# Other buffers for the first layer's weight blocks, and the bonus-r copies ahead of one activation chunk

### What does this kernel compute?

```python
for t in range(S):                       # B, H, S, D = 4, 8, 768, 48
    cur = np.einsum('bhd,bhe->bhde', u[None] * kt, vt)
    y[:, :, t] = np.einsum('bhd,bhde->bhe', rt, state + cur)
    state = wt[:, :, :, None] * state + np.einsum('bhd,bhe->bhde', kt, vt)
x = y.transpose(0, 2, 1, 3).reshape(B * S, H * D)      # 3072 x 384
h = x @ w_in                             # 384 x 2048
g = np.where(h > 0.0, h, np.exp(np.minimum(h, 0.0)) - 1.0)
x = g @ w_out                            # 2048 x 384
h = x @ w_in2
g = h * (1.0 / (1.0 + np.exp(-1.702 * h)))
out = g @ w_out2
```

### Which lines change?

It does four things. The six first weight blocks get other buffers: `expo`, `gate`, the two halves of arena slot 3 (`bonus`, which `bonus_k(1, 1)` writes later), `x2_sb` and `spare`; `y3` becomes a tensor of its own. Blocks 4 and 5 are now loaded by the sync queue in step 0 with the others, and copied and waited for earlier. `bonus_k(1, 1)` moves behind the first split and waits for four low parts. In every later step ScalarE does the four `bonus_r` copies before chunk 14 and the split, no longer behind them.

```diff
-        w1_raw = [x2_y3_flat[:, WF:2 * WF], gate_flat, expo_flat, x2_y3_flat[:, 0:WF], gate_flat, spare[:, :]]
-        w1_turns = [x2_y3_flat[:, 0:WF], spare[:, :], *bonus]
+        w1_raw = [expo_flat, gate_flat, *bonus, x2_flat[:, 0:WF], spare[:, :]]
...
+        def w1_place(f):
+
+            return f if f < NW1 else (4, 5, 2, 3)[(f - NW1) % TURNS]
...
-                for level, fs in ((1, (0, 1)), (2, (2,)), (3, (3,)), (5, (5,))):
+                for level, fs in ((1, (0, 1)), (2, (2,)), (3, (3,)), (4, (4,)), (5, (5,))):
                     sp.wait_ge(upd_first[0], level)
+                    if level == 2:
+                        sp.wait_ge(lev_first[1], 1)
...
                 for f in range(POOL_FIRST):
                     w1_low(f)
-                pool.wait_ge(wlo_done, POOL_FIRST)
-                pool.dma_start(w1_raw[4], weights1[4]).then_inc(w1_first[4], 16)
                 pool.wait_ge(y3c_first, 1)
...
                     whole(g, 13 + s)
                     y_copy(i, 0)
                     y_copy(i, 2)
-                    whole(g, 14 + s)
-                    split(g + 1, 1 - q)
                     if more:
                         for u in range(U):
                             bonus_r(i + 1, u)
+                    whole(g, 14 + s)
+                    split(g + 1, 1 - q)
...
-                for f in range(4):
+                for f in range(5):
                     w1_high(f)
...
-                for pair in range(2):
-                    bonus_k(1, pair)
+                bonus_k(1, 0)
+                w1_high(5)
                 act.wait_ge(y3_first, 2)
-                act.wait_ge(wlo_done, 1)
                 act.activation(*y3_first_view(0), ACT.Copy).then_inc(y3c_first, 1)
...
-                w1_high(4)
                 act.wait_ge(y_done, N_Y - 2)
...
                 first_split()
+                act.wait_ge(wlo_done, 4)
+                bonus_k(1, 1)
                 for u in range(U):
                     bonus_r(1, u)
-                w1_high(5)
                 act.wait_ge(wlo_done, 2)
                 whole(0, 0)
...
                 dve.wait_ge(y3_first, 2)
-                dve.wait_ge(wlo_done, 1)
                 dve.tensor_copy(*y3_first_view(1)).then_inc(y3d_first, 1)
```

More of the change, by code:

```diff
@@ L84, in build @@
         x_raw = sb("x_raw", [P, KT, T])
+        y3 = sb("y3", [P, 1, T])
         expo = sb("expo", [P, 2, T])
@@ L88, in build @@
         g_lo = sb("g_lo", [P, 4, T], F32R)
-        x2_y3 = sb("x2_y3", [P, KT + 1, T])
+        x2_sb = sb("x2_sb", [P, KT, T])
         table = sb("table", [P, 1])
@@ L108, in build @@
         diag = blocks[:, UT:3 * UT // 2]
-        x2_sb, y3 = x2_y3[:, 0:KT], x2_y3[:, KT:KT + 1]
         o_sb = [x_raw, x2_sb]
-        x2_flat = x2_sb.rearrange("p m n -> p (m n)")
-        x2_y3_flat = x2_y3[:].rearrange("p m n -> p (m n)")
+        x2_flat = x2_sb[:].rearrange("p m n -> p (m n)")
         gate_flat, expo_flat = gate[:].rearrange("p f n -> p (f n)"), expo[:].rearrange("p f n -> p (f n)")
         bonus = [arena[:, Q_AT[1] * UT + z * WF:Q_AT[1] * UT + (z + 1) * WF] for z in range(2)]
-        w1_raw = [x2_y3_flat[:, WF:2 * WF], gate_flat, expo_flat, x2_y3_flat[:, 0:WF], gate_flat, spare[:, :]]
-        w1_turns = [x2_y3_flat[:, 0:WF], spare[:, :], *bonus]
+        w1_raw = [expo_flat, gate_flat, *bonus, x2_flat[:, 0:WF], spare[:, :]]
         w2_raw = [kt[:, 0:WF], kt[:, WF:2 * WF]] + [blocks[:, z * WF:(z + 1) * WF] for z in range(3)]
         NW1, NW2 = len(w1_raw), len(w2_raw)
-        TURNS = len(w1_turns)
-        w1_raw += [w1_turns[(f - NW1) % TURNS] for f in range(NW1, NF)]
+        TURNS = NW1 - 2
         X, Y, Z = psum[:, 5, :], psum[:, 6, :], psum[:, 7, :]
@@ L333, in _ @@
                     first_pair(arena[:, WW * UT:(WW + 1) * UT], w_dram, pair, w_first)
-                for level, fs in ((1, (0, 1)), (2, (2,)), (3, (3,)), (5, (5,))):
+                for level, fs in ((1, (0, 1)), (2, (2,)), (3, (3,)), (4, (4,)), (5, (5,))):
                     sp.wait_ge(upd_first[0], level)
+                    if level == 2:
+                        sp.wait_ge(lev_first[1], 1)
                     for f in fs:
-                        sp.dma_start(w1_raw[f], weights1[f]).then_inc(w1_first[f], 16)
+                        sp.dma_start(w1_raw[w1_place(f)], weights1[f]).then_inc(w1_first[f], 16)
                     if level == 1:
@@ L379, in load @@
                 def load(f):
-                    pool.dma_start(w1_raw[f], weights1[f]).then_inc(w1_in[(f - NW1) % TURNS], 16)
+                    pool.dma_start(w1_raw[w1_place(f)], weights1[f]).then_inc(w1_in[w1_place(f) - 2], 16)
                 def fill_gaps(i):
@@ L394, in w1_low @@
                         low = pool.tensor_tensor(w_split[:, at + WF + z * n:at + WF + (z + 1) * n],
-                                                 w1_raw[f][:, z * n:(z + 1) * n],
+                                                 w1_raw[w1_place(f)][:, z * n:(z + 1) * n],
                                                  w_split[:, at + z * n:at + (z + 1) * n].bitcast(F32), ALU.subtract)
@@ L554, in w1_high @@
                     else:
-                        act.wait_ge(w1_in[(f - NW1) % TURNS], 16 * w1_turn(f))
-                    act.activation(w_split[:, 2 * f * WF:2 * f * WF + WF], w1_raw[f],
+                        act.wait_ge(w1_in[w1_place(f) - 2], 16 * w1_turn(f))
+                    act.activation(w_split[:, 2 * f * WF:2 * f * WF + WF], w1_raw[w1_place(f)],
                                    ACT.Copy).then_inc(whi_done, 1)
@@ L886, in w1_low @@
                     at = 2 * f * WF
-                    dve.tensor_tensor(w_split[:, at + WF:at + 2 * WF], w1_raw[f],
+                    dve.tensor_tensor(w_split[:, at + WF:at + 2 * WF], w1_raw[w1_place(f)],
                                       w_split[:, at:at + WF].bitcast(F32), ALU.subtract).then_inc(wlo_done, 1)
```

### What did one profiled run look like?

How to read it: one execution, slowest core, us unless ns; L and a number is a source line. 1 busy time by engine, 2 the same in 40 slices (tenths; PEclk the granted TensorE clock), 3 DMA queues, 4 the chain that set the end, 5 groups by cost and what they waited for, 6 DMA issues and landing times.

```text
span 972.8 us, 25407 instructions
## 1 busy us (share of the span) xinstructions
PE 926.9 (95%) x11104; PEld 900.5 (93%) x11104; DVE 542.1 (56%) x907; ACT 478.9 (49%) x922; POOL 67.4 (7%) x82
## 2 busy tenths in 40 slices
PE   4589999999999999999999999999999999999998
PEld 3479889989899899898999999999999999999998
DVE  8878586586675765865854443434434344334333
ACT  4556746637546557456365764333333333333332
POOL 1260000000000000000000641000000000000000
PEclk9789999999999999999999999999999999999999
DMA  5552211221302212112005520000000000000000
GB/s 169 122 155 75 57 51 27 56 52 27 88 20 54 77 26 57 51 26 57 27 3 190 206 65 1 25 1 25 0 24 0 24 0 16 9 0 25 1 25 25
DMA packets 15726, 47.15 MB, mean 48 GB/s; under 512 B 2864, under 2 KB 6832, under 8 KB 15632
## 3 DMA queue, kind: packets, MB, share of 16 engines
q1 hardware_dynamic: 13536, 40.45, 14.6%
q0 software_dynamic: 1616, 4.89, 1.8%
q10 hardware_dynamic: 480, 0.40, 0.2%
HBM read 35.70 MB, written 8.85 MB: 46 GB/s over the span
## 4 chain that ended last, share of the span: by engine, by line
PE 81%; DVE 7%; ACT 5%; issue 4%; DMA 2%; SPq 0%; POOL 0%; DVEq 0%; ACTq 0%; POOLq 0%
PE psum L1324 37%; PE psum L1337 36%; PE psum L1095 3%; DVE faded L825 1%; DVE gate L859 1%; DVE state L828 1%; DMA x_raw<-x_y 1%; PE psum L1056 1%; PE psum L1172 1%; ACT arena L443 1%; ACT arena L445 1%; PE psum L1137 1%; ACT expo L531 1%; DVE arena L746 1%; DVE arena L752 1%
## 5 line engine op out<-in xcount | busy, mean ns | idle before, releaser
L1324 PE MATMUL psum<-x_hi,w_split 128*128 128x384 f32 x1536 | 391.7, 336 | 0.0
L1337 PE MATMUL psum<-g_hi,w_split 128*128 128x384 f32 x1536 | 390.6, 335 | 0.0
L1324 PEld LDWEIGHTS psum<-x_hi,w_split 128*128 128x128 f32 x1536 | 278.7, 189 | 0.0
L1337 PEld LDWEIGHTS psum<-g_hi,w_split 128*128 128x128 f32 x1536 | 278.0, 188 | 0.0
L1324 PE MATMUL psum<-x_lo,w_split 128*128 128x384 f32 x768 | 261.7, 341 | 8.6 <-DVE x_lo L846 4.4
L1337 PE MATMUL psum<-g_lo,w_split 128*128 128x384 f32 x768 | 260.7, 339 | 2.1 <-issue 1.8
L540 ACT ACTIVATE g_hi<-gate 128x384 fp32r<-128x384 f32 x256 | 134.6, 526 | 185.9 <-DVE gate L859 103.1
L864 DVE TENSOR_TENSOR g_lo<-gate,g_hi 128x384 fp32r<-128x384 f32 x256 | 143.3, 560 | 126.1 <-ACT g_hi L540 126.0
L857 DVE TENSOR_TENSOR gate<-expo,psum 128x384 f32<-128x384 f32 x128 | 70.9, 554 | 160.0 <-ACT expo L536 160.0
L1324 PEld LDWEIGHTS psum<-x_lo,w_split 128*128 128x128 f32 x768 | 144.6, 188 | 12.3 <-issue 10.5
L1337 PEld LDWEIGHTS psum<-g_lo,w_split 128*128 128x128 f32 x768 | 144.4, 188 | 4.5 <-issue 2.6
(11 more groups left out here) (98 smaller groups left out, 484.0 us busy)
## 6 DMA issues: line engine op xcount, KB each, us to landing
v_sb<-v_tokens_dram SPq DMA_DIRECT2D x8, 576.0 KB, 3.9
arena<-w_channels_dram SPq DMA_DIRECT2D x14, 288.0 KB, 5.1
arena<-k_channels_dram SPq DMA_DIRECT2D x14, 288.0 KB, 4.6
arena<-r_channels_dram SPq DMA_DIRECT2D x14, 288.0 KB, 4.7
x_scratch<-x_y SPq DMA_DIRECT2D x7, 576.0 KB, 3.6
arena<-x_scratch SPq DMA_DIRECT2D x1, 4032.0 KB, 13.6
blocks<-weights_dram SPq DMA_DIRECT2D x9, 384.0 KB, 3.2
arena<-weights_dram SPq DMA_DIRECT2D x7, 384.0 KB, 3.6
```

What stands on the lines that cost most here:

```text
L1324: mm = pe.matmul(hidden(f), w_tile(f, lo, m * P), xx, start=n == 0, stop=n == 3 * KT - 1)
L1337: mm = pe.matmul(acc(to, m), w_tile(f, lo, (KT + m) * P), gg, start=f == 0 and n == 0, stop=f == NF - 1 and n == 2)
```

### How fast was the old version?

| what | before |
|---|---|
| median of 3 runs | 970.28 us (970.04 to 974.64) |
| the profiled execution's own time, and its span | 974.64 us, 972.8 us |
| TensorE (PE) busy | 926.9 us, 95% |
| VectorE (DVE) busy | 542.1 us, 56% |
| ScalarE (ACT) busy | 478.9 us, 49% |
| GpSimd (POOL) busy | 67.4 us, 7% |
| r transfer (L275), two issues a step, issue to landing | 4.7 us |
| relu L529, exp L531, gate L859, high copy L540: mean of one | 490, 526, 553, 526 ns |

### Faster or slower?

New time over old: 1.0154, so slower.

The changed kernel takes 986.95 us (median of 6 runs, 984.29 to 988.1) against 970.93 us (median of 6) for the kernel before: ratio 1.0154, 95% interval 1.0131 to 1.0177, about 15 us slower. The profiled execution took 985.94 us with a span of 984.1 us, so the two profiled executions lie 11.3 us apart; that of before was the slowest of its kernel.

The account below looks back on a forecast made before the run. It took a chain across engines as the limit in the first 75 us, then TensorE except for short holes. The terms, -1 +3 and 0 to +3 for the clock, led to a forecast of 973.0 us, range 969.0 to 979.5.

Parts of the forecast that it names:

- the price of the clock: Behind the later steps' holes: a clock fall costs about 1.6 us, given one step in four, under +3 us in all.
- the late split: Later steps: split starts about 185.8, not 183.94; TensorE some 1.9 us later, 1.5 absorbed; about +3 us over six steps.
- the first step: Start of kernel: block 4's earlier split gains 0.9 us, mostly lost waiting for r; with block 5's subtraction, 1 us gain in all.
- The strongest way to the other side: Later steps: r is there when output copies end, split slips only 0.6 us, chain behind shortens; about 967 us.

### Why was the prediction wrong?

The forecast was 973.0 us, with 979.5 as the upper bound; the kernel took 986.95 us. "Hole" is the time in which TensorE stands still before the products of the next group, once in each of six steps.

- The main cause. In each of six steps ScalarE waits for the r transfer ahead of chunk 14 and the split, TensorE stands still for about 3 us, and TensorE's granted clock then falls to half (1.2 instead of 2.4 GHz) for a stretch in which it is fully busy. In the changed kernel's trace the six falls cost 11.5 us. With 13 unneeded products put into each hole, and the split as late as before, the kernel took 975.07 us instead of 986.95, and the clock over the steps was 1.00. The order alone carries it: with the order undone and the new buffers kept the kernel took 970.7 us, and with the new order on the old buffers 985.97 us.

- The step that failed: the price of the clock. The prediction saw that the hole would grow to 3 us and that a fall costs about 1.6 us, but gave a fall one step in four, under 3 us in all. It happened in six of six, once at double length (3.10 us), 11.5 us in all, so the term was too small by a factor of four. Nothing in its rows spoke for such low odds. The stretch of before that a fall followed (clock 0.57 at 68 to 72 us) had TensorE busy for 1.43 of 4 us, and the forecast hole left it as little work, 3 us with none. With six falls at its own price, 9.6 us, its sum would have been 970.28 - 1 + 3 + 9.6 = 981.9 us, outside its range. The sum didn't even hold its own odds: one fall in four steps is 2.4 us and gives 974.7, not 973.0.

- The Trainium skill, page "TensorE: Matmul & The Clock Gate", section "HAM oscillation — how this bites in real kernels", tells of waits of about 3 to 5 us for a transfer between groups of products that make each next group start with a slow clock. This case's trace agrees in the main: six holes of 2.8 to 3.1 us, about as long as the shortest of those waits, and a slow clock behind each. The clock was still 1.00 over the whole of four of these holes and fell at their ends. That a fall needn't happen each time is shown by the kernel with only the new order, whose first hole of 3.26 us had a clock of 1.00 behind it.

- Right: the late split. The prediction had the r transfer landing after the output copies (ScalarE waited 1.50 us for it), the split slipping by 1.9 us (issue of r to split: 9.60 instead of 7.64 us), chunk 15 gaining nothing, and TensorE's later idle time, ahead of the next products of the recurrence, absorbing 1.5 us. That left 0.4 to 0.7 us a step, about 3 us. Measured, with the clock kept up by the extra products: 975.07 - 970.7 = 4.4 us, 0.7 us a step, at the upper end. That later idle time, 1.16 us in step 2 before, is gone in the changed kernel; with the clock kept up it is 1.1 us over all steps, and 9.7 us with the order undone. The hole of before was put at about 1.1 us; it was 0.93 us in step 2 and 0.7 us on average (4.4 us in six), which changes little.

- Right in size, its reason open: the first step. It was put at -1 us, since most of what VectorE gains would be lost in the wait for the r transfer. The new buffers alone gave 970.7 us against 971.88, a gain of 1.2 us with an interval of 0.1 to 2.4. In the execution of that kernel that was profiled, ScalarE's bonus-r copies did wait for r, 0.97 us, and started at 50.69 us, later than the 49.18 of before. In that of the changed kernel they started at 49.13 us with no idle time ahead of them, behind the second half of bonus k, which now runs behind the first split, from 47.51 to 49.22 us. TensorE's clock at the start differs between executions as well: over the first 52 us it was 0.87 in the kernel before and 0.82 with the same code up to there. So no run shows which wait the gain comes from, and that the size came out is in part luck. What comes from GpSimd's earlier subtraction of block 5 was not tried by itself.

- The strongest way to the other side, about 967 us, didn't come: it needed r to be there when the output copies end. What lay behind it, a short slip of the split and a shorter chain behind it, is real, though. With chunk 14 put ahead of the bonus-r copies, and these ahead of the split, chunk 15's relu starts right after the split and the kernel takes 964.21 us, ratio 0.9934 (0.9917 to 0.995) to the kernel before.

Laid out by the runs, the loss is -1.2 us for the buffers, +4.4 for the late split and +11.9 for the clock, together +15.1 us. These are differences of neighbouring medians, so their sum says nothing by itself. The changed kernel's median is from another set of runs; by the ratios to the kernel before, 1.0154 and 1.0036, the clock's share is 11.5 us, as in the trace.

### What carries over to other kernels?

Before work is moved ahead of something that TensorE waits for, ask what the moved work itself waits for: work that an engine does in order turns one transfer's landing into a wait of all that stands behind it (here ScalarE waited 1.50 us for r, with chunk 14 and the split behind). Put ready work ahead of it, to cover the transfer. And when a change lengthens a hole of TensorE, price the stretch behind the hole too: here 2 us more of idle time cost 0.7 us by itself and another 2 us by the clock.

### What did the runs show of the hardware?

The holes before the split that the granted clock fell behind were 2.6 to 3.35 us long with nearly nothing in them; behind one of 3.26 us it stayed at 1.00, and so it did behind all of those in the other kernels, 1.71 us at most. Two shorter ones that came close together were followed by a fall: in the execution of before, idle times of 1.38 and 1.74 us that ended at 64.83 and 67.22 us, with 0.65 us of products between them, stand ahead of the clock of 0.57. The fall came late: in four of the changed kernel's six holes the clock is still 1.00 over the whole hole (0.97 and 0.89 in the other two), and behind the hole that ended at 186.32 us the clock averaged 0.75 over the first us and 0.57 over the next 3.4. So the profile shows the price as longer products, 10.9 us more busy time over the whole kernel, and only the hole itself as a wait.
